# A second layer by seven products of quarter sums instead of eight

## The chip, the cores and the metric

The kernel runs on one core of one Trainium2 chip. The metric is the time of one execution on the device in microseconds; lower is better. Five engines work side by side, each through its own queue in order: TensorE (PE, with its weight loads shown apart as PEld), VectorE (DVE), ScalarE (ACT), GpSimd (POOL) and SyncE (SP, here a queue that only starts DMAs). They meet only through semaphores.

## The reference

An attention over pooled keys and values makes x, 4608 tokens of 512 numbers. Two layers follow, each an expansion to 2048, a function by element, and a product back to 512:

```python
# layer 1                       # layer 2
h = x @ w_in                    h = x @ w_in          # (4608 x 512) @ (512 x 2048)
g = h - np.tanh(h)              g = h if h >= 1, 0 if h <= -1, else (h + 1)**2 / 4
x = g @ w_out                   out = g @ w_out       # (4608 x 2048) @ (2048 x 512)
```

All data are float32. The attention has 8 batches of 576 tokens, 8 heads of 64.

## The kernel before, in words

Every large product is made from float32 numbers cut in two fp32r parts, hi (the number rounded by an ACT copy) and lo (the rest, by a DVE or POOL subtraction). A product is hi x hi + lo x hi + hi x lo, three matmuls.

The kernel walks over 18 blocks of 512 tokens (`NB` = 9 blocks in each layer, TOK = 4608, NT = 512), and in a block over the 16 chunks f of 128 columns of h (`FC`). One pair of block and chunk is a step s; there are 288. A step has two parts on PE. `form_h` (L480) makes h for one chunk: 4 pieces of the inner dimension by 3 terms, 12 matmuls of 128x128 weights by 512 columns, into one of two PSUM banks `h_ps`. `add_y` (L498) multiplies g of the step before last (LAG = 2) with `w_out` and adds to the four banks `y_ps`, another 12 matmuls; in layer 2 g is the weight and w_out the moving side, so that the output comes with tokens in the partitions. Between the two, ACT and DVE form g (`form_h` L747 and L631, `split_g` L758 and L642): for layer 2 ACT computes relu(h/2 + 1/2), DVE min(r, 1) x r and then the max with h, ACT rounds it to `g_hi`, DVE subtracts to `g_lo`.

Layer 1 writes its result, transposed, to `x2_scratch` in DRAM; layer 2 reads it in pieces of 128x512 (`split_x2`, L369, L741, L625). Each layer's weights stay in SBUF as hi and lo (`wi_hi`, `wi_lo`, `wo_hi`, `wo_lo`); layer 2's replace layer 1's chunk by chunk in the last block of layer 1 (`split_w_in`, `split_w_out`). POOL's only part in that is wi_lo (L806) and the DMAs that store results (L817).

The order is written out by hand: the list `order` names stages, filled slot by slot from `side` (L143 to L192) and the loop at L250, and every engine walks that list and runs the stages that it has a part in. The attention of layer 1's blocks is laid between the steps of the block before. No stage of layer 2 has PE wait for a neighbour of the same step: with two banks and a lag of two steps there is a whole step between a bank's last matmul and its reuse.

Of the kernel before, what the change touches and what calls it, by code (L numbers as in the profile page):

```python
# [9 lines left out]
def build(nc, q, k, v, w1_in, w1_out, w2_in, w2_out, x2_scratch, out):  # L10
# [18 lines left out]
    STEPS = 2 * NB * FC  # L29
# [8 lines left out]
    with ctx:  # L38
# [3 lines left out]
        def sem(name):  # L42
# [3 lines left out]
        wi_hi, wi_lo = (sb(n, [P, FC, KC, P], f32r) for n in ("wi_hi", "wi_lo"))  # L46
        wo_hi, wo_lo = (sb(n, [P, FC, DM], f32r) for n in ("wo_hi", "wo_lo"))
        x_hi, x_lo = (sb(n, [P, 2, KC, NT], f32r) for n in ("x_hi", "x_lo"))
        g_hi, g_lo = (sb(n, [P, 2, NT], f32r) for n in ("g_hi", "g_lo"))
        act_buf = sb("act_buf", [P, 2, NT])  # L50
        y_buf = sb("y_buf", [P, 4, NT])
        ring = sb("ring", [P, RING, NT])
        v_pool = sb("v_pool", [SP, 2, H * D])
        kT = sb("kT", [P, 2, PAIRS, 2, SP])
        y_flat = y_buf[:, :, :].rearrange("p m n -> p (m n)")


        pT = [sb("pT", [P, 2, NT])[:, :, :], y_buf[:, 0:2, :], act_buf[:, :, :]]


        pair_pT = y_flat.rearrange("p (h n) -> p h n", h=H)

        prob = [sb("prob", [P, H, SP])[:, :, :],
                y_flat[:, 2 * NT:2 * NT + H * SP].rearrange("p (h s) -> p h s", h=H),
                kT[:, 1, :, :, :].rearrange("p m i s -> p (m i) s")]

        k_pool = prob[0].rearrange("p h s -> p (h s)")[0:SP, 0:H * D]
        row_max, row_sum = (sb(n, [P, 2, H]) for n in ("row_max", "row_sum"))
        ident = sb("ident", [P, P])
        half = sb("half", [P, 2])  # L70

# [38 lines left out]
        s_y_out = [sem(f"s_y_out{i}") for i in range(4)]  # L110

# [67 lines left out]
        for layer in range(2):  # L179
            for f in range(FC):  # L180
                if layer == 0:
                    if f >= W_AHEAD:
                        at(2 * (f - W_AHEAD) + 6, "split_w_in", 0, f)
                    if f >= 3:
                        at(2 * (f - 3) + 5, "split_w_out", 0, f)
                else:
                    s = (NB - 1) * FC + f
                    at(2 * s + 3, "split_w_in", 1, f)
                    at(2 * (s + LAG) + 2, "split_w_out", 1, f)
        for n in range(NB, 2 * NB):  # L190
            for m in range(KC):
                at(2 * FC * (n - 1) + 8 * m + 5, "split_x2", n, m)  # L192
# [57 lines left out]
        for slot in range(2 * (STEPS + LAG)):  # L250
# [23 lines left out]
        def put(stage, args, consumed, transfers=1, spare=None):  # L274
# [8 lines left out]
        for stage, args in order:  # L283
            if stage == "pool_k":
                b, h = args
                put(stage, args, (s_kp, b * H + h + 1), spare=h if b < 2 and h < KC else None)
            elif stage == "pool_v":
# [5 lines left out]
                put(stage, args, (s_vp[by], v_count[by]), spare=h - KC if b == 1 and h >= KC else None)  # L293
            elif stage == "transpose_q":
                put(stage, args, (s_qT_ps, args[0] + 1), transfers=len(tile_halves(args[0])))
            elif stage == "split_w_in":
                put(stage, args, (s_wi_lo, args[0] * FC + args[1] + 1))
            elif stage == "split_w_out":
                put(stage, args, (s_wo_lo, args[0] * FC + args[1] + 1))
            elif stage == "split_x2":  # L300
                put(stage, args, (s_x_lo, TILES + (args[0] - NB) * KC + args[1] + 1))
# [14 lines left out]
        def x_pieces(n):  # L316
            return TPB * (n + 1) if n < NB else TILES + KC * (n - NB + 1)
# [3 lines left out]
        def sync_program(e):  # L321
# [47 lines left out]
            def split_x2(n, m):  # L369
                i, _, consumed = place["split_x2", (n, m)]  # L370
                buf = free(i, consumed)
                e.wait_ge(stored[m], 16 * (n - NB + 1))
                e.dma_start(buf, x2_scratch[m * P:(m + 1) * P, (n - NB) * NT:(n - NB + 1) * NT]).then_inc(loaded[i], 16)

# [3 lines left out]
            def add_y(s):  # L378
                n, f = divmod(s, FC)
                if n < 2 * NB - 1 or f < FC - 1:  # L380
                    return
                for m in range(4):
                    e.wait_ge(s_y_out[m], n + 1)
                    t0 = (n % NB) * NT
                    e.dma_start(out[t0 + m * P:t0 + (m + 1) * P, :], y_buf[:, m, :]).then_inc(stored_last[m], 16)

            part = {"pool_k": pool_k, "pool_v": pool_v, "transpose_q": transpose_q, "load_q": load_q, "split_w_in": split_w_in,
                    "split_w_out": split_w_out, "split_x2": split_x2, "narrow_ring": narrow_ring, "add_y": add_y}
# [3 lines left out]
            for m in range(4):  # L392
                e.wait_ge(stored_last[m], 16)
# [3 lines left out]
        def tensor_program(e):  # L397
# [82 lines left out]
            def form_h(s):  # L480
                n, f = divmod(s, FC)
                layer, bank = n // NB, h_ps[s % 2]
                if f == 0:
                    e.wait_ge(s_x_hi, x_pieces(n))
                if n % NB == 0:
                    e.wait_ge(s_wi_lo, layer * FC + f + 1)
# [11 lines left out]
            def add_y(s):  # L498
                n, f = divmod(s, FC)
                layer, first, last = n // NB, f == 0, f == FC - 1  # L500
                e.wait_ge(s_g_lo, s + 1)
                if n % NB == 0:
                    e.wait_ge(s_wo_lo, layer * FC + f + 1)
                hi, lo = g_hi[:, s % 2, :], g_lo[:, s % 2, :]
                for m in range(4):
# [3 lines left out]
                    if layer == 0:  # L509
                        e.matmul(y_ps[m], wo_hi[:, f, part], hi, start=first, stop=False)  # L510
                        e.matmul(y_ps[m], wo_hi[:, f, part], lo, start=False, stop=False)  # L511
                        i = e.matmul(y_ps[m], wo_lo[:, f, part], hi, start=False, stop=last)  # L512
                    else:
                        e.matmul(y_ps[m], hi[:, part], wo_hi[:, f, :], start=first, stop=False)  # L514
                        e.matmul(y_ps[m], lo[:, part], wo_hi[:, f, :], start=False, stop=False)  # L515
                        i = e.matmul(y_ps[m], hi[:, part], wo_lo[:, f, :], start=False, stop=last)  # L516
                    if last:
                        i.then_inc(s_y_bank, 1)
                    elif m == 3:
                        i.then_inc(s_y, 1)  # L520

# [4 lines left out]
            for stage, args in order:  # L526
                if stage in part:
                    part[stage](*args)

        def vector_program(e):
# [92 lines left out]
            def split_x2(n, m):  # L625
                slot = place["split_x2", (n, m)][0]
                e.wait_ge(s_x_hi, TILES + (n - NB) * KC + m + 1)
                e.tensor_tensor(x_lo[:, n % 2, m, :], buffer_of(slot), x_hi[:, n % 2, m, :].bitcast(f32),
                                ALU.subtract).then_inc(s_x_lo, 1)

            def form_h(s):  # L631
                n = s // FC
                bank, buf = h_ps[s % 2], act_buf[:, s % 2, :]
                e.wait_ge(s_t, s + 1)
                if n < NB:
                    e.tensor_tensor(buf, bank, buf, ALU.subtract).then_inc(s_g, 1)  # L636
                else:
                    e.scalar_tensor_tensor(buf, buf, 1.0, buf, ALU.min, ALU.mult).then_inc(s_q2, 1)  # L638
                    e.wait_ge(s_q2, s + 1 - NB * FC)
                    e.tensor_tensor(buf, bank, buf, ALU.max).then_inc(s_g, 1)  # L640
# [17 lines left out]

            part = {"pool_k": pool_k, "pool_v": pool_v, "clear_kT": clear_kT, "shuffle_q": shuffle_q,
# [201 lines left out]
```

## Time and profile before

| | us |
|---|---|
| median of 3 runs | 1732.11 |
| lowest, highest | 1728.32, 1732.16 |
| profiled execution | 1729.8 |
| its span, first to last instruction | 1728.0 |
| PE busy | 1701.4 |
| DVE, ACT, POOL busy | 795.6, 483.6, 188.6 |

PE is the matmuls; a matmul's record includes the time until its results have drained, so that records overlap and the distance from start to start is the pace. PEld is the weight load before each matmul. Idle time of an engine counts only where the engine is on the chain that ends last.

### The profile page before, as it was taken

What the parts mean: (1) busy time and instruction counts of PE and PEld (TensorE: products, weight loads), DVE (VectorE), ACT (ScalarE), POOL (GpSimd) and SP (SyncE); (2) the same over time, 40 slices, a digit from 0 to 9 for tenths busy, and PEclk for the clock granted to TensorE, in tenths of its full rate; (3) what the DMA queues carried; (4) which work ended last, traced back from release to release, by engine and by line L of the source; (5) the groups of instructions that cost most, each with busy time, mean ns of one, the idle gap of its engine ahead of it and who ended that gap; (6) DMA issues with size and microseconds to landing.
All of it is one profiled execution on the core that took longest, in us unless ns stands there. A gap on an engine that the chain in (4) does not pass through costs nothing.

```text
span 1728.0 us, 20475 instructions
## 1 busy us (share of the span) xinstructions
PE 1701.4 (98%) x8088; PEld 1401.1 (81%) x8088; DVE 795.6 (46%) x1212; ACT 483.6 (28%) x843; POOL 188.6 (11%) x292
## 2 busy tenths in 40 slices
PE   7999999999999999999999999999999999999999
PEld 6787887888878878788888888888888888888887
DVE  8555445455364454634444343434343443434333
ACT  3342222222222222222244222222222222222222
POOL 5412102012030020300022000000000000000000
PEclk9999999999999999999999999999999999999999
DMA  5432122021121111211043000000000010100000
GB/s 163 115 84 73 27 56 48 7 62 43 33 66 37 33 42 37 68 31 43 23 118 116 25 29 21 25 25 19 30 19 31 16 34 13 37 6 25 1 25 25
DMA packets 120192, 74.76 MB, mean 43 GB/s; under 512 B 80928, under 2 KB 97312, under 8 KB 120096
## 3 DMA queue, kind: packets, MB, share of 16 engines
q1 hardware_dynamic: 114656, 55.62, 12.9%
q0 software_dynamic: 5440, 17.83, 2.7%
q8 instruction: 64, 1.05, 0.3%
q14 instruction: 32, 0.26, 0.1%
HBM read 54.53 MB, written 18.87 MB: 42 GB/s over the span
## 4 chain that ended last, share of the span: by engine, by line
PE 93%; DVE 4%; DMA 1%; ACT 0%; issue 0%; SPq 0%; POOL 0%; DVEq 0%
PE h_ps L490 15%; PE h_ps L491 15%; PE h_ps L495 15%; PE y_banks L514 8%; PE y_banks L516 8%; PE y_banks L515 8%; PE y_banks L510 7%; PE y_banks L511 7%; PE y_banks L512 7%; DVE prob L540 3%; PE a_banks L436 2%; PE a_banks L474 2%; PE a_banks L445 1%; DMA ring<-in_k 1%; DMA ring<-in_q 1%
## 5 line engine op out<-in xcount | busy, mean ns | idle before, releaser
L490 PE MATMUL h_ps<-x_hi,wi_hi 128*128 128x512 f32 x1152 | 453.3, 393 | 0.0
L491 PE MATMUL h_ps<-x_hi,wi_lo 128*128 128x512 f32 x1152 | 449.3, 390 | 0.0
L638 DVE SCALAR_TENSOR_TENSOR act_buf<-act_buf 128x512 f32<-128x512 f32 x144 | 99.6, 692 | 459.5 <-ACT act_buf L756 459.5
L495 PE MATMUL h_ps<-x_lo,wi_hi 128*128 128x512 f32 x1152 | 308.1, 389 | 0.0
L636 DVE TENSOR_TENSOR act_buf<-h_ps,act_buf 128x512 f32<-128x512 f32 x144 | 99.4, 690 | 361.3 <-ACT act_buf L754 361.3
L756 ACT ACTIVATE act_buf<-h_ps,half 128x512 f32<-128x512 f32 x144 | 99.4, 690 | 574.7 <-PE h_ps L495 574.7
L490 PEld LDWEIGHTS h_ps<-x_hi,wi_hi 128*128 128x128 f32 x1152 | 216.8, 188 | 45.2 <-issue 1.1
L495 PEld LDWEIGHTS h_ps<-x_lo,wi_hi 128*128 128x128 f32 x1152 | 216.3, 188 | 45.4
L491 PEld LDWEIGHTS h_ps<-x_hi,wi_lo 128*128 128x128 f32 x1152 | 216.8, 188 | 44.2
L510 PE MATMUL y_banks<-g_hi,wo_hi 128*128 128x512 f32 x576 | 229.9, 399 | 0.0
L511 PE MATMUL y_banks<-g_lo,wo_hi 128*128 128x512 f32 x576 | 225.0, 391 | 0.0
L512 PE MATMUL y_banks<-g_hi,wo_lo 128*128 128x512 f32 x576 | 224.9, 390 | 0.0
L514 PE MATMUL y_banks<-wo_hi,g_hi 128*128 128x512 f32 x576 | 224.2, 389 | 0.1
L516 PE MATMUL y_banks<-wo_lo,g_hi 128*128 128x512 f32 x576 | 224.1, 389 | 0.0
L515 PE MATMUL y_banks<-wo_hi,g_lo 128*128 128x512 f32 x576 | 224.1, 389 | 0.0
L754 ACT ACTIVATE act_buf<-h_ps 128x512 f32<-128x512 f32 x144 | 86.0, 597 | 446.4 <-PE h_ps L495 446.4
L645 DVE TENSOR_TENSOR g_lo<-act_buf,g_hi 128x512 fp32r<-128x512 f32 x288 | 199.8, 694 | 0.7 <-ACT g_hi L762 0.7
L762 ACT ACTIVATE g_hi<-act_buf 128x512 fp32r<-128x512 f32 x288 | 179.5, 623 | 1.6 <-PE y_banks L516 1.6
L510 PEld LDWEIGHTS y_banks<-g_hi,wo_hi 128*128 128x128 f32 x576 | 108.5, 188 | 25.7 <-issue 4.5
L512 PEld LDWEIGHTS y_banks<-g_hi,wo_lo 128*128 128x128 f32 x576 | 108.4, 188 | 23.3
L514 PEld LDWEIGHTS y_banks<-wo_hi,g_hi 128*128 128x128 f32 x576 | 108.1, 188 | 22.9 <-DVE g_lo L645 0.5
L515 PEld LDWEIGHTS y_banks<-wo_hi,g_lo 128*128 128x128 f32 x576 | 108.2, 188 | 22.5
(96 smaller groups left out, 1253.6 us busy)
## 6 DMA issues: line engine op xcount, KB each, us to landing
x_scratch<-y_buf POOLq DMA_DIRECT2D x36, 256.0 KB, 2.9
ring<-x_scratch SPq DMA_DIRECT2D x36, 256.0 KB
ring<-in_v SPq DMA_DIRECT2D x60, 144.0 KB
ring<-in_moe_w_in SPq DMA_DIRECT2D x32, 256.0 KB
ring<-in_moe_w_out SPq DMA_DIRECT2D x32, 256.0 KB
out_y<-y_buf POOLq DMA_DIRECT2D x32, 256.0 KB, 2.6
ring<-in_k SPq DMA_DIRECT2D x56, 144.0 KB
ring<-in_q SPq DMA_DIRECT2D x496, 16.0 KB
```

What stands on the lines that cost most here:

```text
L490: e.matmul(bank, wi_hi[:, f, c, :], x_hi[:, n % 2, c, :], start=c == 0, stop=False)
L491: e.matmul(bank, wi_lo[:, f, c, :], x_hi[:, n % 2, c, :], start=False, stop=False)
L495: i = e.matmul(bank, wi_hi[:, f, c, :], x_lo[:, n % 2, c, :], start=False, stop=c == KC - 1)
L510: e.matmul(y_ps[m], wo_hi[:, f, part], hi, start=first, stop=False)
L511: e.matmul(y_ps[m], wo_hi[:, f, part], lo, start=False, stop=False)
L512: i = e.matmul(y_ps[m], wo_lo[:, f, part], hi, start=False, stop=last)
L514: e.matmul(y_ps[m], hi[:, part], wo_hi[:, f, :], start=first, stop=False)
L515: e.matmul(y_ps[m], lo[:, part], wo_hi[:, f, :], start=False, stop=False)
L516: i = e.matmul(y_ps[m], hi[:, part], wo_lo[:, f, :], start=False, stop=last)
L638: e.scalar_tensor_tensor(buf, buf, 1.0, buf, ALU.min, ALU.mult).then_inc(s_q2, 1)
L645: e.tensor_tensor(lo, buf, hi.bitcast(f32), ALU.subtract).then_inc(s_g_lo, 1)
L762: e.activation(g_hi[:, s % 2, :], act_buf[:, s % 2, :], ACT.Copy).then_inc(s_g_hi, 1)
```

## The change

Layer 1 is as before. Layer 2 takes blocks of 768 tokens, two halves of `HN` = 384 (`SB2` = 6 blocks), and pairs the chunks f and f + 8 (`GP` = 8 pairs); one block and pair is a group, 48 in all. For a group, h is a product of a 2x2 arrangement of quarters: two token halves, two halves of the inner dimension, two chunks. It is formed by seven products of sums of quarters, after Strassen and Winograd, in place of eight products of quarters. A product has 6 matmuls of 384 columns (2 inner pieces, 3 terms). Two PSUM banks take them in turn: products 0, 2, 5, 6 in `h_ps[0]`, products 1, 3, 4 in `h_ps[1]`. They add up there, and between products the running sums are read out: ACT copies product 0 to `p1`, DVE forms u2, u3, h21, h22, h12 by adding a bank and an SBUF tile, and h11 is read in the bank. The four results pass through relu, min-multiply, max, rounding and rest as before, now 384 columns wide, and each is used in 9 matmuls of g as weight by 512 columns of w_out; the 36 of a group stand between the next group's products.

Seven sums of x (`c_hi`, `c_lo`) are formed for each block, from a load of 1.5 MB: some are plain quarters, others differences t1 to t4 that POOL computes. The seven weight sums of each pair are formed in block 0 by POOL and ACT (POOL: 3 sums, one difference and 7 rests a group, each 256 columns), saved to DRAM (256 KB each), and loaded again in blocks 1 to 5 into a ring of 10 slots. SBUF is one arena in which these tiles lie over tiles that layer 1 no longer needs.

```diff
+            def product(g, r):                                  # TensorE
+                i = R7 * g + r
+                sblk, j = divmod(g, GP)
+                if sblk == 0:
+                    e.wait_ge(s_w2_lo, i + 1)
+                else:
+                    e.wait_ge(w_in_slot[i % WSLOTS], 16 * loads_until(i))
...
+                if r == 0:
+                    e.wait_ge(*((s_h12, g) if g else (s_g, STEPS - 1)))
+                elif r == 1:
+                    e.wait_ge(*((s_h21, g) if g else (s_g, STEPS)))
+                elif r == 2:
+                    e.wait_ge(s_p1, g + 1)
+                elif r == 3:
+                    e.wait_ge(s_u2, g + 1)
+                elif r == 4:
+                    e.wait_ge(s_u3, g + 1)
+                elif r == 5:
+                    e.wait_ge(s_act, 4 * g + 1)
+                else:
+                    e.wait_ge(s_h22, g + 1)
+                bank, w = h_ps[0 if r in IN_A else 1][:, 0:HN], slot_of(i)
+                opens = r in (0, 1, 5)
+                for c in range(2):
+                    e.matmul(bank, w[:, 0, c, :], c_hi[:, r, c, :], start=opens and c == 0, stop=False, skip_group_check=True)
+                    e.matmul(bank, w[:, 1, c, :], c_hi[:, r, c, :], start=False, stop=False, skip_group_check=True)
+                for c in range(2):
+                    done = e.matmul(bank, w[:, 0, c, :], c_lo[:, r, c, :], start=False, stop=c == 1, skip_group_check=True)
+                done.then_inc(s_prod, 1)
...
+            product(0, 0)
+            product(0, 1)
+            add_y(STEPS - 2)
+            product(0, 2)
+            add_y(STEPS - 1)
+            for r in range(3, R7):
+                product(0, r)
+            for g in range(1, GROUPS):
+                product(g, 0)
+                product(g, 1)
+                add_y2(g - 1, 0, 4)
+                product(g, 2)
+                add_y2(g - 1, 4, 8)
+                product(g, 3)
+                add_y2(g - 1, 8, 17)
+                product(g, 4)
+                add_y2(g - 1, 17, 26)
+                product(g, 5)
+                add_y2(g - 1, 26, 32)
+                product(g, 6)
+                add_y2(g - 1, 32, 36)
+            add_y2(GROUPS - 1, 0, 36)
...
+            def activate(g, k):                                 # VectorE
+                n = 4 * g + k + 1
+                h = (h_ps[0][:, 0:HN], h21[:, :], h22[:, :], h12[:, :])[k]
+                e.wait_ge(s_r, n)
+                e.scalar_tensor_tensor(r2[:, k, :], r2[:, k, :], 1.0, r2[:, k, :], ALU.min, ALU.mult).then_inc(s_rr, 1)
+                e.wait_ge(s_rr, n)
+                e.tensor_tensor(r2[:, k, :], h, r2[:, k, :], ALU.max).then_inc(s_act, 1)
...
+            for g in range(GROUPS):
+                sblk, j = divmod(g, GP)
+                ends = j == GP - 1 and sblk + 1 < SB2
+                form_u2(g)
+                if g == 0:
+                    add_y(STEPS - 1)
+                else:
+                    rest_of_g(g - 1, 3)
+                if ends:
+                    x_sum(sblk + 1, 0)
+                activate(g, 0)
+                form_u3(g)
+                rest_of_g(g, 0)
+                if ends:
+                    x_sum(sblk + 1, 1)
+                form_h21(g)
+                activate(g, 1)
+                if ends:
+                    x_sum(sblk + 1, 2)
+                form_h22(g)
+                rest_of_g(g, 1)
+                if g == 0:
+                    split_w_out(1, FC - 2)
+                    split_w_out(1, FC - 1)
+                activate(g, 2)
+                form_h12(g)
+                rest_of_g(g, 2)
+                activate(g, 3)
...
+            for g in range(GROUPS):                             # ScalarE
+                sblk, j = divmod(g, GP)
+                ends, sums = j == GP - 1 and sblk + 1 < SB2, g + 1 < GP
+                keep_p1(g)
+                if j == 0 and sblk:
+                    x_sum(sblk, 6)
+                if g == 0:
+                    add_y(STEPS - 1)
+                else:
+                    round_g(g - 1, 3)
+                if j == 1 and sblk:
+                    store_y2(sblk - 1, 1)
+                if ends:
+                    x_sum(sblk + 1, 0)
+                ramp(g, 0)
...
+                round_g(g, 1)
+                if j == 0 and sblk:
+                    store_y2(sblk - 1, 0)
+                if sums:
+                    w_sum(R7 * (g + 1) + 5)
+                if ends:
+                    x_sum(sblk + 1, 4)
+                ramp(g, 2)
+                if sums:
+                    w_sum(R7 * (g + 1) + 6)
+                if g == 0:
+                    split_w_out(1, FC - 2)
+                    split_w_out(1, FC - 1)
+                round_g(g, 2)
+                if ends:
+                    x_sum(sblk + 1, 5)
+                ramp(g, 3)
...
+            for g in range(GROUPS):                             # GpSimd
+                sblk, j = divmod(g, GP)
+                if g + 1 < GP:
+                    w_sums(g + 1)
+                    for r in range(R7):
+                        w_rest(R7 * (g + 1) + r)
+                if j == 0 and sblk:
+                    for r in (4, 5, 6):
+                        x_sum(sblk, r)
+                    store_y2(sblk - 1, 0)
+                if j == 1 and sblk:
+                    store_y2(sblk - 1, 1)
+                if j == GP - 2 and sblk + 1 < SB2:
+                    form_t(sblk + 1, 1)
+                    form_t(sblk + 1, 2)
+                    form_t(sblk + 1, 3)
+                if j == GP - 1 and sblk + 1 < SB2:
+                    x_sum(sblk + 1, 3)
```

POOL's `x_sum` for product 4 forms t4 first, and that waits for DVE's c_lo of product 1. `ramp`, `round_g` and `rest_of_g` are the relu, the rounding and the subtraction of before. The weight loads wait only for the product ten places earlier.

## Rows read from the trace of the kernel before

**Rows 1.** The page, parts 1 and 2: busy time, and granted clock by slice.
```profile
PE 1701.4 (98%) x8088; PEld 1401.1 (81%) x8088; DVE 795.6 (46%) x1212; ACT 483.6 (28%) x843; POOL 188.6 (11%) x292
...
PEclk9999999999999999999999999999999999999999
```

**Rows 2.** The page, part 4: the chain that ended last, by engine.
```profile
PE 93%; DVE 4%; DMA 1%; ACT 0%; issue 0%; SPq 0%; POOL 0%; DVEq 0%
```

**Rows 3.** Busy time by stretch: us, PE, PEld, DVE, ACT, POOL, clock, DMA share, GB/s.
```profile
860.00:943.00 83.00, 83.00 (x368) 68.73 (x367) 36.68 (x51) 36.23 (x64) 22.07 (x19) 1.00 0.41 119
945.00:1728.00 783.00, 779.61 (x3439) 644.88 (x3437) 315.56 (x483) 200.33 (x338) 19.28 (x36) 1.00 0.07 23
```

**Rows 4.** The chain in order of time, 1380 to 1420: start us, us, what.
```profile
1399.73 0.91 PE h_ps L495 x4
1405.17 0.91 PE h_ps L495 x4
```

**Rows 5.** Timeline of layer 2: start us, us, engine, line, out<-in, shapes.
```profile
1400.47 0.39 PE L514 MATMUL y_banks<-wo_hi,g_hi 128*128 128x512 f32 x1
1400.47 0.19 PEld L515 LDWEIGHTS y_banks<-wo_hi,g_lo 128*128 128x128 f32 x1
1400.70 0.39 PE L515 MATMUL y_banks<-wo_hi,g_lo 128*128 128x512 f32 x1
```

**Rows 6.** Timeline of PE and PEld where matmuls are short.
```profile
27.20 1.03 PEld L436 LDWEIGHTS a_banks<-kT,pT 128*128 128x128 f32 x8 [0.17 <-issue]
...
30.30 2.35 PE L400 MATMUL h_ps<-ident 128*128 128x256 bf16 x20
```

**Rows 7.** Groups by line and shape: busy us, mean ns, idle before.
```profile
L490 PEld LDWEIGHTS h_ps<-x_hi,wi_hi 128*128 128x128 f32 x1152 | 216.8, 188 | 45.2 <-issue 1.1
...
L762 ACT ACTIVATE g_hi<-act_buf 128x512 fp32r<-128x512 f32 x288 | 179.5, 623 | 1.6 <-PE y_banks L516 1.6
...
L640 DVE TENSOR_TENSOR act_buf<-h_ps,act_buf 128x512 f32<-128x512 f32 x144 | 99.5, 691 | 4.9
...
L756 ACT ACTIVATE act_buf<-h_ps,half 128x512 f32<-128x512 f32 x144 | 99.4, 690 | 574.7 <-PE h_ps L495 574.7
...
L806 POOL TENSOR_TENSOR wi_lo<-ring,wi_hi 128x512 fp32r<-128x512 f32 x32 | 44.1, 1379 | 203.1 <-ACT wi_hi L731 203.0
...
L571 DVE TENSOR_TENSOR prob<-a_banks,row_max 128x576 f32<-128x576 f32 x34 | 25.8, 757 | 1.2
...
L797 POOL TENSOR_TENSOR ring<-ring 72x256 f32<-72x256 f32 x58 | 47.6, 821 | 249.1 <-DMA ring<-in_v 248.9
```

**Rows 8.** Timeline where PE hands over to ACT, and ACT to DVE.
```profile
1399.79 0.84 PE L495 MATMUL h_ps<-x_lo,wi_hi 128*128 128x512 f32 x3
...
1400.67 0.69 ACT L756 ACTIVATE act_buf<-h_ps,half 128x512 f32<-128x512 f32 x1 [4.23 <-PE h_ps L495]
...
1401.39 0.69 DVE L638 SCALAR_TENSOR_TENSOR act_buf<-act_buf 128x512 f32<-128x512 f32 x1 [3.43 <-ACT act_buf L756]
```

**Rows 9.** Timeline of DVE and POOL where they meet, and PE after DVE.
```profile
19.28 1.00 DVE L583 TENSOR_TENSOR prob<-prob,row_sum 128x576 f32<-128x576 f32 x1
19.74 0.85 POOL L799 TENSOR_TENSOR ring<-ring 72x128 f32<-72x128 f32 x1
...
20.33 0.41 PE L445 MATMUL a_banks<-ident,prob 128*72 128x128 f32 x2 [0.28 <-DVE prob L583]
...
70.84 1.30 POOL L806 TENSOR_TENSOR wi_lo<-ring,wi_hi 128x512 fp32r<-128x512 f32 x1 [3.02 <-ACT wi_hi L731]
71.28 0.69 DVE L636 TENSOR_TENSOR act_buf<-h_ps,act_buf 128x512 f32<-128x512 f32 x1 [1.67 <-ACT act_buf L754]
...
929.11 1.35 POOL L806 TENSOR_TENSOR wi_lo<-ring,wi_hi 128x512 fp32r<-128x512 f32 x1 [4.09 <-ACT wi_hi L731]
929.58 1.43 DVE L628 TENSOR_TENSOR x_lo<-ring,x_hi 128x512 fp32r<-128x512 f32 x1 [0.27 <-ACT x_hi L745]
```

**Rows 10.** DMA issues: KB each, median us to landing.
```profile
x_scratch<-y_buf POOLq DMA_DIRECT2D x36, 256.0 KB, 2.9
```

More of the change, by code:

```diff
@@ L249, in build @@
         then("narrow_ring")
-        for slot in range(2 * (STEPS + LAG)):
+        for slot in range(2 * STEPS + 1):
             for stage, args in side.get(slot, []):
@@ L272, in build, with settle @@
         turn, size = 0, RING
-        def put(stage, args, consumed, transfers=1, spare=None):
+        def settle(stage, args, consumed, transfers=1, spare=None):
             nonlocal turn
@@ L281, in put @@
             tenant[i] = consumed
-        for stage, args in order:
+        for stage, args in order + [("split_w_out", (1, f)) for f in (FC - 2, FC - 1)]:
             if stage == "pool_k":
                 b, h = args
-                put(stage, args, (s_kp, b * H + h + 1), spare=h if b < 2 and h < KC else None)
+                settle(stage, args, (s_kp, b * H + h + 1), spare=h if b < 2 and h < KC else None)
             elif stage == "pool_v":
@@ L508, in add_y @@
                     part = slice(m * P, (m + 1) * P)
[L509 to L516, printed above, removed]
+                    e.matmul(y_ps[m], wo_hi[:, f, part], hi, start=first, stop=False)
+                    e.matmul(y_ps[m], wo_hi[:, f, part], lo, start=False, stop=False)
+                    i = e.matmul(y_ps[m], wo_lo[:, f, part], hi, start=False, stop=last)
                     if last:
@@ new lines, in form_u3, with form_h21, form_h22 @@
+            def form_u3(g):
+                e.wait_ge(s_prod, R7 * g + 4)
+                e.tensor_tensor(u3[:, :], h_ps[1][:, 0:HN], p1[:, :], ALU.add).then_inc(s_u3, 1)
+            def form_h21(g):
+                e.wait_ge(s_prod, R7 * g + 5)
+                e.tensor_tensor(h21[:, :], h_ps[1][:, 0:HN], p1[:, :], ALU.add).then_inc(s_h21, 1)
+            def form_h22(g):
+                e.wait_ge(s_prod, R7 * g + 6)
+                e.wait_ge(s_u3, g + 1)
+                e.tensor_tensor(h22[:, :], h_ps[0][:, 0:HN], u3[:, :], ALU.add).then_inc(s_h22, 1)
@@ new lines, in x_sum @@
+            def x_sum(sblk, r):
+                if r == 1:
+                    form_t(sblk, 1)
+                    form_t(sblk, 2)
+                elif r == 3 and sblk == 0:
+                    form_t(sblk, 3)
+                elif r == 4:
+                    form_t(sblk, 4)
+                if r < 3:
+                    return
+                e.wait_ge(s_c_hi, R7 * sblk + r + 1)
+                e.tensor_tensor(c_lo[:, r, :, :], sum_of(sblk, r), c_hi[:, r, :, :].bitcast(f32),
+                                ALU.subtract).then_inc(s_c_lo["gpsimd"], 1)
@@ L820, in gpsimd_program, with store_y2 @@
+            def store_y2(sblk, half_t):
+                for m in range(TC):
+                    n = 2 * TC * sblk + TC * half_t + m
+                    t0 = (2 * sblk + half_t) * HN + m * P
+                    e.wait_ge(s_y2_out, n + 1)
+                    e.dma_start(out[t0:t0 + P, :], y_buf[:, n % 4, :]).then_inc(out_done[n % 4], 16)
+            part = {"pool_v": pool_v, "split_w_in": split_w_in, "add_y": add_y, "x_sum": x_sum, "w_sums": w_sums,
+                    "w_sum": w_rest}
             e.memset(ident[:, :], 0.0).then_inc(s_ones, 1)
```

410 lines of the change are left out of this document (329 added, 81 removed).

## The prediction

> **What bounds the kernel now.** I read the page first: TensorE is busy 98% of the span with its clock granted in full [rows 1], and the chain of waits that ended last is PE for 93% [rows 2]. Then the stretches: the layer that changes lies from about 945 us to the end, and there PE is busy for 779.6 of 783.0 us, DVE, ACT and POOL for 316, 200 and 19 [rows 3]. So there a microsecond of PE is a microsecond of the kernel, and anything that makes PE wait is new. The chain gives the pace: step after step of 24 matmuls is 5.44 us apart [rows 4], 226.7 ns per matmul of 512 columns, each behind a weight load of its own [rows 5].
>
> **What the change takes from PE.** A group is 768 tokens by two chunks of h; there are 48. Before, its h took 36 matmuls of 512 columns; now it takes 7 products of 6 matmuls of 384 columns, 42 of them. The second matmul keeps its 36. So 48 x 36 x 226.7 ns = 391.7 us are replaced by 2016 matmuls of an untimed kind. 512 columns at 2.4 GHz are 213.3 ns; the rows show 226.7, 13.3 more. If that excess is per matmul, 384 columns cost 160 + 13.3 = 173.3 ns; if it grows with the columns, 170.0. A load is recorded as 188 ns [rows 7] but follows its neighbour after 0.12 us where the matmuls are shorter (8 loads in 1.03 us) [rows 6], so it is hidden below 173 too; were it not, 188 ns would be the price, and if nothing shrank, 226.7. I take 173.3, nearest to the rows of the same kind: 349.4 us, a gain of **42.3 us** (49.0 at 170.0; 12.7 at 188; a loss of 65.3 at 226.7).
>
> The Trainium skill ("TensorE: Matmul & The Clock Gate", section "Back-to-back issue gap") gives a warm gap of columns / 2.4 + 2.5 ns: 215.8 for 512, which this trace contradicts (226.7), and 162.5 for 384; by it the gain would be an estimated 64.1 us.
>
> **What must now hand over within a group.** A group is 42 x 0.1733 + 36 x 0.2267 = 15.44 us of PE. Counted from its product 0, with the 4, 4, 9, 9, 6 and 4 y matmuls laid between, products 1 to 6 start at 1.04, 2.99, 4.94, 8.02, 11.10 and 13.50. Before, h waited for nobody nearby; now the partial sums live in two banks, and products wait for DVE and ACT. Durations for 384 columns from [rows 7]: DVE 691 ns at 512 and 757 at 576 give 0.56 us; the ACT ramp (690 at 512) 0.58, ACT copies 0.50; for 768 columns DVE 0.95, ACT 0.87, POOL (1379 at 512, 821 at 256) 1.9. A result is usable 0.2 us after the last matmul's slot (0.39 us of record against 0.227 of pace, then 0.04 until ACT starts); ACT to DVE is 0.03, DVE to PE 0.05 [rows 8, 9].
>
> Plain groups (31: those with no weight sums, no block change). Let E be the end of product 5. h22 is formed at E+0.76, its ramp ends at E+1.38, the two DVE steps at E+2.57, form_h12, queued behind them, at E+3.16; product 6 ended in time. PE has six y matmuls, product 6 and four y matmuls to do, 1.36 + 1.04 + 0.91 = 3.31 us. The next product 0 needs h12 at 3.21: 0.1 to spare. I put 2 us on all 31 together (0 to 0.2 us each).
>
> **What POOL does to DVE.** A DVE operation with two SBUF inputs that starts while POOL runs a tensor_tensor does not run beside it: L628 took 1.43 us and ended 0.55 us after POOL's L806. L636, whose one input is in PSUM, took its usual 0.69 beside POOL. And POOL waits in turn (L799 took 0.85 and ended 0.31 after L583) [rows 9]. Of a group's 17 DVE operations 11 have two SBUF inputs (the min-multiply, the max but for k=0, rest_of_g). Before, POOL was nearly empty in this layer; now it forms weight sums in block 0 and x sums around each change of block, in pieces of 0.8 and 1.9 us. By the order written in the loops, in microseconds from the group's start:
>
> - Last group of a block (5 of them; "ends"). POOL's c_lo of product 3 is ready to start at 7.9 us, DVE's c_lo 1 holds it to 8.6, so it runs to 10.5, and form_t 4 to about 12.5 to 13.0. DVE's activate k=1 (ready 10.5) loses its max to that until 13.4, c_lo 2 follows to 14.4, and only then form_h22, 15.0 instead of 12.9: product 6 starts 1.5 us late. Now ACT's x_sum 4 lets POOL's next 1.9 us piece start at 14.9; rest_of_g k=1 ends at 17.3, activate k=2 at 18.5, h12 at 19.0. Product 0 of the next block starts at 19.1, not 15.44: 3.7 us each, 18.5 in all.
> - First group of blocks 1 to 5: POOL's c_lo 5 and c_lo 6 hold activate k=3 to 5.6 us, u2 to 6.2, product 3 is 1.3 late; later store_y2's three ACT copies (0.6 each) stand before ramp k=2 and cost 0.9: 2.2 each, 11 in all.
> - Blocks 1 to 4: form_t 1 to 3, 5.7 us of POOL in one run, start when the 1.5 MB of x land, in a phase I can't fix. They cost up to 5 us over the tail of a group, nothing over its start; 1.5 each, 6 in all.
> - Block 0, groups 1 to 6: 11 POOL pieces of 0.8 us, 8.8 of 15.4 us. Two of them fall on the tail (activate k=2 and its max end about 15.7, h12 16.3): 0.9 each, 5.4 in all.
> - Group 0 has no y matmuls of its own to fill the waits: form_u3 is queued behind activate k=0, which waits for ACT's copies of the last y (product 4 is 2 us late), product 6 waits 2 for h22, and before activate k=2 DVE stands at two split_w_out that ACT reaches only after ramp k=2: 4 more. 8.4 in all.
>
> Together 51.3 us of new PE waits. From below: without POOL's part 12.9 remain (group 0's 8.4 and 5 x 0.9 for the ACT copies). From above: if PE waited out all of POOL's x pieces (4 differences and 4 rests at each of 5 changes of block, 1.9 each) 76 more, 89.
>
> **What I cost at nothing.** 280 weight loads of 256 KB, 7 a group, are 1.84 MB in 15.4 us, 119 GB/s; exactly that ran in 860 to 943 us at 41% of the DMA engines, with PE busy for 83.0 of 83 us [rows 3]. A slot comes free ten products ahead, some 20 us, against 2.9 us to land 256 KB [rows 10]; SP has only these, the raw loads and x. A 1.5 MB load of x ahead of them adds about 5 us by the same share, still covered. Were that cover gone, each product would wait for its load. POOL's out stores are as many bytes as before. The last y copies and stores lie behind the last matmul as before. Nothing of the clock changes: no wait above is long, and it was granted in full after busier interruptions in layer 1 [rows 1].
>
> **Sum.** -42.3 + 51.3 = +9.0 us. On the profiled execution (1729.8 us; span 1728.0) 1738.8; the median of the three runs stands 2.3 above that execution, so **1741 us**.
>
> **The rivals.**
> 1. POOL's hold is absorbed. It is faster: the mechanism is the order of product and y matmuls on PE, which gives every wait 1 to 4 us of y work first. For it: DVE has 9.5 us of work in 15.4, and early in a group there is slack of 1 to 3 us. Against it: the tail has 0.1. It decides once the waits total less than 42.3 us; with 12.9 the change is -29.4, **1703**.
> 2. The weight load sets the pace of 384 columns, 188 ns. For it: load and matmul alternate one to one, and no row has fp32r matmuls this short. Against: loads 0.12 us apart. Gain 12.7, waits 51.3: +38.6, **1771**.
> 3. The 13.3 ns belong to 512 fp32r columns and go with shorter ones. For it: 20 warm-up matmuls of 256 bf16 columns take 2.35 us (0.30 of it the last one's record), 108 ns each, 1.3 above their columns [rows 6]. Against: another type, another load. At 161.3 ns the gain is 66.5: -66.5 + 51.3 = -15.2, **1717**. The skill's figure above points the same way.
> 4. Weight sums and x sums hold DVE worse than the walk says: PE stands still for every x piece, 89 us of waits, +46.7, **1779**. For it: the pieces come in runs, up to three without a pause. Against: early in a group PE has other work.
> That the change doesn't do what it says (fewer columns on PE) I exclude from the counts in the code.
>
> **How the numbers follow.** My forecast 0.50 (own range 1725 to 1762), rival 1 0.27, rival 2 0.10, rival 3 0.08, rival 4 0.05. A change under 0.3% (5.2 us) is what a measurement of this kernel can't tell from none. Faster: 0.24 of rival 1, 0.06 of rival 3, 0.03 of my own low edge, 0.33. Same: 0.14 of mine, 0.03 and 0.02 of the two, 0.19. Slower: 0.33 of mine and rivals 2 and 4, 0.48. The range runs from just above rival 1's full gain to rivals 2 and 4: 1704 to 1771.
>
> **What would show it.** Start to start of the new product's matmuls: 0.173 us (0.188 for rival 2, 0.161 for rival 3). A plain group of 15.4 to 15.6 us. PE idle time put down to DVE's h12, h22 and u2, some 8 us per change of block, with DVE's min-multiply and rest_of_g at 1 to 2 us beside POOL there and 0.56 elsewhere; were these long and PE still gapless, rival 1 is right. PE waiting for a DMA of weights would refute the part costed at nothing. The prediction is wrong if the pace is not within 170 to 175 ns, or if the waits add up to less than 40 us.

## The result, and the profile after

The changed kernel takes **1763.2 us** (median of 4 runs, 1760.6 to 1764.8) against 1730.2 for the kernel before on the same chip: ratio 1.019, 95% interval [1.018, 1.021], slower by 33 us. Forecast were 1741 us with slower at 0.48. Direction and range held; the size did not.

The profiled execution took 1760.6 us with a span of 1758.5. The page's rows for busy time, granted clock and the chain of waits (after; compare [rows 1, 2]):

```profile
PE 1688.2 (96%) x8376; PEld 1431.1 (81%) x8376; DVE 991.3 (56%) x1560; ACT 574.2 (33%) x1051; POOL 342.7 (19%) x416
...
PEclk9999999999999999999998999999999999999999
...
PE 82%; DVE 10%; issue 3%; ACT 2%; DMA 1%; POOL 0%; SPq 0%; ACTq 0%; DVEq 0%; POOLq 0%
```

PE has 13 us less to do, but the chain now runs 10% of the span through DVE, and one slice of the granted clock is lower. By stretches (after; columns as in [rows 3]; the first two lines are block 0 from the last 5.5 us of its first group on, and block 1):

```profile
956.00:1081.00 125.00, 113.75 (x546) 99.61 (x547) 89.36 (x128) 53.78 (x115) 72.57 (x73) 0.96 0.45 156
1081.00:1213.00 132.00, 127.13 (x625) 112.03 (x625) 84.69 (x140) 47.02 (x86) 19.46 (x14) 1.00 0.45 136
...
1748.00:1758.00 10.00, 0.38 (x2) 0.00 (x0) 0.00 (x0) 0.93 (x2) 1.57 (x3) 0.78 0.21 79
```

Layer 2 before was gapless [rows 3]; now PE stands for 5 us in a block of 132, and 10 us pass at the end with no matmul in them. What PE waited for in layer 2 (after: us in total, times, longest):

```profile
PE h_ps L662 <- DVE h L873: 25.0, 21, 5.8
PE h_ps L662 <- DVE h L868: 4.6, 7, 1.3
PE h_ps L662 <- POOL w_ring L1234: 3.4, 1, 3.4
PE h_ps L662 <- DVE u L855: 3.0, 6, 0.5
```

L873 forms h12, L868 h22, L855 one of the u. None is a wait for a DMA. The length of each group, from its first matmul to the next one's, worked out from the starts of PE's matmuls:

```
after    0      1      2      3      4      5      6      7
block 0  24.49  17.96  16.25  16.25  16.25  16.25  16.25  20.32
block 1  16.93  18.44  15.74  15.75  15.75  15.73  15.73  17.89
block 3  16.93  19.52  17.33  15.73  15.73  15.73  15.73  17.89
```

(Block 2 is like block 1, and block 4 like block 3. In block 5 every group behind the first takes 15.73 or 15.74 us.) A group with nothing beside it is 15.73 us. The excess stands where POOL works: block 0, the last group of a block, and the first two or three of the next.

Layer 2's first product starts 1.6 us later than its first matmul did before (layer 1 is unchanged; it varies by some 4 us between the runs below). From there to the last matmul are 811.4 us against 789.4, and from the last matmul to the end 10.1 against 3.3. 1.6 + 22.0 + 6.8 = 30.4 us, the difference of the spans.

**The end.** The last store, the last piece of the chain in order of time, after:

```profile
1749.31 0.54 POOL out_y L1242
```

The last store is issued by 1749.85 and seen as landed at 1752.0. Then one instruction is left on the record, the drain that closes POOL's program: 1752.28 to 1758.22, 5.94 us. Before, SP had the last four stores (issues of the kernel before: KB each, us to landing), and nothing of that kind stood at the end:

```profile
out_y<-y_buf POOLq DMA_DIRECT2D x32, 256.0 KB, 2.6
...
out_y<-y_buf SPq DMA_DIRECT2D x4, 256.0 KB, 2.0
```

**POOL's hold on DVE.** Groups by line and shape from 1081 to 1700, after (busy us, mean ns; columns as in [rows 7]):

```profile
L879 DVE SCALAR_TENSOR_TENSOR r<-r 128x384 f32<-128x384 f32 x150 | 104.4, 696 | 90.2 <-ACT r L1064 87.1
...
L881 DVE TENSOR_TENSOR r<-h,r 128x384 f32<-128x384 f32 x112 | 76.2, 680 | 3.9
L881 DVE TENSOR_TENSOR r<-h_ps,r 128x384 f32<-128x384 f32 x38 | 21.2, 558 | 1.3
...
L1195 POOL TENSOR_TENSOR c_lo<-x_raw,c_hi 128x768 fp32r<-128x768 f32 x10 | 22.2, 2223 | 358.3 <-ACT c_hi L1032 358.2
```

The same line L881 is 558 ns on average where one input is in PSUM, and 680 where both are in SBUF. In the last group of block 0, DVE, then POOL, then PE:

```profile
1072.83 0.95 DVE L879 SCALAR_TENSOR_TENSOR r<-r 128x384 f32<-128x384 f32 x1 [0.69 <-ACT r L1064]
1073.81 2.08 DVE L881 TENSOR_TENSOR r<-h,r 128x384 f32<-128x384 f32 x1
1075.82 0.94 DVE L849 TENSOR_TENSOR c_lo<-x_raw,c_hi 128x768 fp32r<-128x768 f32 x1
1076.69 0.54 DVE L868 TENSOR_TENSOR h<-h_ps,u 128x384 f32<-128x384 f32 x1
...
1077.92 1.90 DVE L879 SCALAR_TENSOR_TENSOR r<-r 128x384 f32<-128x384 f32 x1 [0.22 <-ACT r L1064]
```
```profile
1071.01 2.36 POOL L1195 TENSOR_TENSOR c_lo<-x_raw,c_hi 128x768 fp32r<-128x768 f32 x1 [3.72 <-ACT c_hi L1032]
1073.32 2.16 POOL L1215 TENSOR_TENSOR t_mid<-x_raw,t_mid 128x768 f32<-128x768 f32 x1
1077.26 2.14 POOL L1195 TENSOR_TENSOR c_lo<-t_mid,c_hi 128x768 fp32r<-128x768 f32 x1 [1.78 <-ACT c_hi L1032]
```
```profile
1077.38 0.41 PE L662 MATMUL h_ps<-c_hi,w_ring 128*128 128x384 f32 x1 [1.30 <-DVE h L868]
...
1081.02 0.41 PE L662 MATMUL h_ps<-c_hi,w_ring 128*128 128x384 f32 x1 [1.44 <-DVE h L873]
```

The max (L881) starts at 1073.81 and ends at 1075.89, 0.41 us after POOL's t4 (1075.48); h22, queued behind it and c_lo, is late, and PE waits 1.30. Then POOL's next rest holds L879 to 1079.82, h12 comes late, and PE waits 1.44. The Trainium skill ("SBUF — State Buffer", section "Who interferes with whom") says that a DVE instruction with two SBUF inputs and a GpSimd instruction that reads SBUF exclude each other, the second to start being blocked until the first is done; these rows agree, 2.08 us beside POOL's 2.16.

**The clock.** In block 3, POOL's three differences fell on the tail of group 1, and PE waited 3.61 us. Behind that (PE, after):

```profile
1380.77 0.41 PE L662 MATMUL h_ps<-c_hi,w_ring 128*128 128x384 f32 x1 [3.61 <-DVE h L873]
1381.02 0.33 PE L663 MATMUL h_ps<-c_hi,w_ring 128*128 128x384 f32 x1
1381.19 0.34 PE L662 MATMUL h_ps<-c_hi,w_ring 128*128 128x384 f32 x1
...
1382.12 0.52 PE L662 MATMUL h_ps<-c_hi,w_ring 128*128 128x384 f32 x1
1382.44 0.52 PE L663 MATMUL h_ps<-c_hi,w_ring 128*128 128x384 f32 x1
```

Start to start goes from 0.17 to 0.32 us: the granted clock is at its lower level, 1.2 GHz, for 3.4 us from 1381.6, and the group that follows takes 17.33 us in place of 15.73. The same happens at 1514.7, at the end of a wait of 3.07 us. The longest stretch is in groups 0 and 1, 10.24 us from 955.0. PE's two longest waits there, and the stretch (after; columns as in [rows 3]):

```profile
954.11 0.41 PE L662 MATMUL h_ps<-c_hi,w_ring 128*128 128x384 f32 x1 [3.44 <-POOL w_ring L1234]
...
961.48 0.66 PE L662 MATMUL h_ps<-c_hi,w_ring 128*128 128x384 f32 x1 [5.83 <-DVE h L873]
```
```profile
955.00:965.20 10.20, 4.37 (x15) 3.89 (x14) 6.03 (x8) 3.44 (x7) 4.70 (x6) 0.50 0.68 244
```

The clock fell 0.9 us after the wait of 3.44 us had ended and before the wait of 5.83 us began (at 955.65), so the longer wait did not bring it about. PE worked for only 4.37 us of the stretch; at half the pace that is an estimated 2.2 us lost.

**The pace.** The y matmuls behind the last product (PE, after):

```profile
1739.11 0.39 PE L692 MATMUL a_banks<-wo_lo,g_hi 128*128 128x512 f32 x1
1739.34 0.40 PE L688 MATMUL a_banks<-wo_hi,g_hi 128*128 128x512 f32 x1
1739.57 0.40 PE L690 MATMUL a_banks<-wo_hi,g_lo 128*128 128x512 f32 x1
1739.81 0.39 PE L692 MATMUL a_banks<-wo_lo,g_hi 128*128 128x512 f32 x1
```

The first matmuls of 512 columns behind those of 384 stand 0.23 to 0.24 us apart, where the kernel before has 226.7 ns throughout [rows 5]. The table in experiment 5 has the means.

### The profile page after: what moved, and what is told of

Its sections match the earlier page's. It is cut to its first block, busy times and chain, and to the rows that moved or that the text cites. A ratio compares the mean times of both kernels' runs of the same rounds, so it can differ in the third digit from the quotient of the medians.

```text
span 1758.5 us, 22744 instructions
## 1 busy us (share of the span) xinstructions
PE 1688.2 (96%) x8376; PEld 1431.1 (81%) x8376; DVE 991.3 (56%) x1560; ACT 574.2 (33%) x1051; POOL 342.7 (19%) x416
## 4 chain that ended last, share of the span: by engine, by line
PE 82%; DVE 10%; issue 3%; ACT 2%; DMA 1%; POOL 0%; SPq 0%; ACTq 0%; DVEq 0%; POOLq 0%
PE y_banks L626 7%; PE h_ps L607 7%; PE y_banks L628 7%; PE h_ps L608 7%; PE y_banks L627 7%; PE h_ps L612 7%; PE h_ps L662 6%; PE h_ps L663 6%; PE h_ps L665 6%; PE y_banks L688 4%; PE y_banks L690 4%; PE y_banks L692 4%; DVE r L879 3%; DVE prob L738 2%; PE a_banks L553 2%
## 5 line engine op out<-in xcount | busy, mean ns | idle before, releaser
L662 PE MATMUL h_ps<-c_hi,w_ring 128*128 128x384 f32 x672 | 231.9, 345 | 38.1 <-DVE h L873 25.0
L607 PE MATMUL h_ps<-x_hi,wi_hi 128*128 128x512 f32 x576 | 229.4, 398 | 0.0
L663 PE MATMUL h_ps<-c_hi,w_ring 128*128 128x384 f32 x672 | 228.5, 340 | 0.0
L608 PE MATMUL h_ps<-x_hi,wi_lo 128*128 128x512 f32 x576 | 225.5, 392 | 0.0
L879 DVE SCALAR_TENSOR_TENSOR r<-r 128x384 f32<-128x384 f32 x192 | 135.8, 707 | 110.7 <-ACT r L1064 107.1
L662 PEld LDWEIGHTS h_ps<-c_hi,w_ring 128*128 128x128 f32 x672 | 127.4, 190 | 68.6 <-issue 54.8
L665 PE MATMUL h_ps<-c_lo,w_ring 128*128 128x384 f32 x672 | 173.3, 339 | 0.0
L1071 ACT ACTIVATE g_hi<-r 128x384 fp32r<-128x384 f32 x192 | 100.7, 525 | 207.2 <-DVE r L881 198.5
L612 PE MATMUL h_ps<-x_lo,wi_hi 128*128 128x512 f32 x576 | 154.2, 390 | 0.0
L1064 ACT ACTIVATE r<-h,half 128x384 f32<-128x384 f32 x144 | 88.8, 616 | 175.6 <-DVE h L863 150.1
L663 PEld LDWEIGHTS h_ps<-c_hi,w_ring 128*128 128x128 f32 x672 | 127.8, 190 | 9.4
L607 PEld LDWEIGHTS h_ps<-x_hi,wi_hi 128*128 128x128 f32 x576 | 108.8, 189 | 22.7 <-issue 1.1
```

What stands on the lines that cost most here:

```text
L607: e.matmul(bank, wi_hi[:, f, c, :], x_hi[:, n % 2, c, :], start=c == 0, stop=False)
L608: e.matmul(bank, wi_lo[:, f, c, :], x_hi[:, n % 2, c, :], start=False, stop=False)
L612: i = e.matmul(bank, wi_hi[:, f, c, :], x_lo[:, n % 2, c, :], start=False, stop=c == KC - 1)
L662: e.matmul(bank, w[:, 0, c, :], c_hi[:, r, c, :], start=opens and c == 0, stop=False, skip_group_check=True)
L663: e.matmul(bank, w[:, 1, c, :], c_hi[:, r, c, :], start=False, stop=False, skip_group_check=True)
L665: done = e.matmul(bank, w[:, 0, c, :], c_lo[:, r, c, :], start=False, stop=c == 1, skip_group_check=True)
```

## The experiments

Each comparison is with the kernel before, run on the same chip beside it: the first four with 1732.4 us, the last two with 1731.0. The changed kernel's 1763.2 us were measured beside 1730.2 for the kernel before, so a gain given against them carries some 2 us of scatter; where a gain is small, the traces are compared by stretches. The theory: POOL's hold on DVE makes most of the new waits, and what is missing from the forecast lies in the last stores and in PE's pace. The rivals: DVE and ACT are simply too late with their own work, or the hand-over of weights is.

**1. The last six stores by SP.**

```diff
             store_y2(SB2 - 1, 0)      # gone from POOL
             store_y2(SB2 - 1, 1)
+            for n in range(2 * TC * (SB2 - 1), 2 * TC * SB2):          # SP
+                e.wait_ge(s_y2_out, n + 1)
+                e.dma_start(out[n * P:(n + 1) * P, :], y_buf[:, n % 4, :]).then_inc(out_last[n % 4], 16)
```

> The last block's six output stores are issued by SP instead of POOL; all else is the changed kernel (1763.2). Theory (the end is long because POOL's queue must land its own last stores and then drains for 5.9 us): last matmul to end falls from 10.1 to about 3.3 us, as before the change; time 1756 to 1757. Rival (the end is that long for whoever stores last, or the drain lasts from the program's end in any case): 1761 to 1763.

Measured: 1754.5 us, ratio 1.014 [1.012, 1.016], 1.5 below the expected range; from last matmul to end 3.18 us in place of 10.08, as expected. The last piece of its chain, ACT's copy of the last y:

```profile
1748.29 0.60 ACT y_buf L1098
```

The stores' issue and POOL's closing drain are off the path: 6.9 us of the trace. The median fell by 8.7; the 1.8 beyond that lies within the two kernels' scatter.

**2. POOL's sums of x made 8 columns wide in blocks 1 to 5.**

```diff
+                w = slice(0, 8 if sblk else HN)
-                e.tensor_tensor(c_lo[:, r, :, :], sum_of(sblk, r), c_hi[:, r, :, :].bitcast(f32),
+                e.tensor_tensor(c_lo[:, r, :, w], sum_of(sblk, r)[:, :, w], c_hi[:, r, :, w].bitcast(f32),
...             # the differences t1 to t4 likewise
```

> POOL's x pieces (t1 to t4 and the rests of products 3 to 6) for blocks 1 to 5 are done on 8 of 384 columns (t1 of block 1 whole), so most of these sums are left out; number and order of all instructions stay. Theory (POOL's hold on DVE's two-input operations makes the waits around a change of block): groups with form_t 1 to 3 fall to about 15.7 us, the last group of a block from 17.9 to about 16.3, the first from 16.9 to about 16.3; some 26 to 30 us in all, time 1733 to 1738. Rival (DVE's own extra rests and ACT's x_sum copies in front of the ramps make the waits): last and first groups stay within 0.5 us of 17.9 and 16.9, and only the middle ones gain: 1748 to 1755.

Measured: 1729.8 us, ratio 0.999 [0.998, 1.000], 33.5 us less than the changed kernel and 3 below the theory's range. In the traces, 31.5 of them lie between the first product and the last matmul; some 3 of these are the two stretches of half clock in blocks 3 and 4, which did not occur. Last groups of a block take 15.73 us (20.32 and 17.89 before this edit), first groups 16.14 (16.93), second and third 15.73 to 15.75 (up to 19.52). DVE in the same stretch:

```profile
L879 DVE SCALAR_TENSOR_TENSOR r<-r 128x384 f32<-128x384 f32 x157 | 87.7, 558 | 102.6 <-ACT r L1064 98.6
...
L881 DVE TENSOR_TENSOR r<-h,r 128x384 f32<-128x384 f32 x117 | 65.4, 559 | 4.1
...
L881 DVE TENSOR_TENSOR r<-h_ps,r 128x384 f32<-128x384 f32 x40 | 22.3, 557 | 1.4
```

Both forms of L881 are now alike. DVE and ACT still did all their x work here, so being late with their own work explains only the 0.4 us that is left in each first group; that rival falls. Nor did PE wait for POOL's sums of x themselves: the one wait of the changed kernel's layer 2 that is put down to POOL is for a weight sum (L1234). What PE paid for was the time that POOL's pieces held DVE.

**3. POOL's weight sums made 8 columns wide** (each group's but the first's).

```diff
+                w = slice(0, 8 if g else P)
-                raw, one, two = w_raw[g % 2], w_sum[:, 0, :, :], w_sum[:, 1, :, :]
+                raw, one, two = w_raw[g % 2][:, :, :, w], w_sum[:, 0, :, w], w_sum[:, 1, :, w]
...             # the rests of the sums from the eleventh on likewise
```

> POOL's weight pieces of block 0, from the second pair on, are done on 8 of 128 columns (rests from the 11th on), so most of these sums are left out. Theory: groups 2 to 6 fall from 16.25 to 15.75 us, group 0 and 1 gain 3 to 4 us together; 5 to 7 us in all, 1756 to 1758. Rival (the 0.5 us of these groups come from ACT's weight copies before the ramps): 16.2 us stay, 1760 to 1763.

Measured: 1757.4 us, ratio 1.016 [1.013, 1.018]. Groups 2 to 6 take 15.73 us in place of 16.25: the weight sums cost 0.5 us in each. The time is in the theory's range. Group 0 fell from 24.49 to 22.06, and 8.5 of its 10.7 us of waits stayed (PE, 930 to 985):

```profile
PE h_ps L662 <- DVE h L873: 4.9, 1, 4.9
PE h_ps L662 <- DVE h L868: 2.2, 1, 2.2
PE h_ps L662 <- DVE u L859: 1.4, 1, 1.4
```

So group 0 is mostly not a matter of the weight sums; experiments 4 and 6 change its order.

**4. The two last `split_w_out` moved from group 0 to group 2**, on DVE and ACT.

```diff
+                if g == 2:
+                    split_w_out(1, FC - 2)
+                    split_w_out(1, FC - 1)
-                if g == 0:
-                    split_w_out(1, FC - 2)
-                    split_w_out(1, FC - 1)
```

> The last two w_out chunks are split in group 2, behind rest_of_g of k=0, instead of in group 0 ahead of activate k=2. Theory (DVE standing at them keeps h12, and PE stops 6.2 us, after which the clock is granted at half for 10 us): product 0 of group 1 waits under 2.5 us and the clock stays in full after it; 5 to 8 us in all, 1755 to 1758. Rival (h12 is late in any case, since POOL holds DVE there): under 2 us, 1761 to 1763.

Measured: 1757.6 us, ratio 1.016 [1.013, 1.018]. The waits in the same stretch:

```profile
PE h_ps L662 <- POOL w_ring L1234: 3.5, 1, 3.5
PE h_ps L662 <- DVE u L859: 1.4, 1, 1.4
PE h_ps L662 <- DVE h L873: 1.3, 2, 0.9
```

The wait for h12 is nearly gone (5.8 to 0.9), and group 0 is 4.2 us shorter, but group 1 took 1 us more and the clock still fell for 10.24 us, from 951.1. The expectation had the half clock follow the wait for h12, which the rows above do not bear out: there it fell before that wait. Here it fell in the wait of 3.5 us for product 6, which is left (a weight rest and h22, queued behind activate k=1, end together there). The time is in the theory's range, but only half of the theory held; in experiment 6, where both waits are gone, the clock stays in full. Nor are the 5.6 us by which the median fell all the edit's: from the first product to the last matmul this trace is only 1.9 us shorter. Groups 0 and 1 gained 3.2 together, and POOL's differences for the next block happened to fall worse (half clock in blocks 1, 2 and 4).

**5. Two widths in the kernel before**: 10 of the 12 h matmuls of a step of layer 2 cut to 384 columns.

```diff
+                short = slice(0, 384 if layer else NT)
-                    e.matmul(bank, wi_lo[:, f, c, :], x_hi[:, n % 2, c, :], start=False, stop=False)
+                    e.matmul(bank[:, short], wi_lo[:, f, c, :], x_hi[:, n % 2, c, short], start=False, stop=False)
...             # hi x hi but for the first, lo x hi but for the last, likewise
```

> The kernel before, where in the second layer 10 of the 12 h matmuls of each step take 384 columns in place of 512 (left out: the last 128 columns of most h terms of that layer). Nothing else runs there that the kernel before did not run: no weight streaming, no sums on POOL. It tests why the y matmuls of the changed kernel cost 231 ns in place of 226.7. Theory A, the mixture itself: some ten 512-column matmuls that follow 384-column ones cost about 231 ns, and the 384-column ones about 175: a step of 10 x 175 + 14 x 231 = 4.98 us, 144 steps, and a time of about 1732 - 144 x (5.44 - 4.98) = 1666 us. Rival B, the traffic of the changed kernel (weights streamed, POOL, DVE): here the steps go at 10 x 173.3 + 14 x 226.7 = 4.91 us, about 1655 us, the 512-column matmuls at 226.7 ns.

Measured: 1665.3 us, ratio 0.962 [0.961, 0.964]; a step is 4.973 us (median) where the steady paces give 4.907. Mean ns from the start of the n-th matmul of a run of one width to the next of that width:

```
n                         1      2      3      4      5      6      7      8      9     10
512 columns, after       229.3  233.3  235.8  224.5  230.8  235.8  228.3  232.5
512 columns, this one    229.1  233.3  235.8  224.2  230.8  235.8  228.3  232.5  230.8  226.6
384 columns, after       173.1  176.0  175.4  177.4  174.3  173.4  173.3  173.3  173.3  173.3
384 columns, this one    170.9  175.0  177.5  185.0  175.9  181.7  173.3  173.3  173.4
```

The 512-column sequence repeats to 0.3 ns in a kernel without weight streaming and without POOL's sums in that layer: theory A. Both widths settle, at 226.7 and 173.3 ns; what costs is the change from one to the other. Rows of this kernel, where the run of 512 is longer:

```profile
1205.35 0.39 PE L519 MATMUL y_banks<-wo_lo,g_hi 128*128 128x512 f32 x1
1205.58 0.39 PE L517 MATMUL y_banks<-wo_hi,g_hi 128*128 128x512 f32 x1
1205.80 0.39 PE L518 MATMUL y_banks<-wo_hi,g_lo 128*128 128x512 f32 x1
```

Why the pace swings so after a change of width stays open.

**6. All causes out together**: edit 1 and edit 4; in group 0 form_u3 ahead of activate k=0, and h22 and h12 earlier; ACT's copies of y in first groups behind the ramp of k=2; and the x sums of blocks 1 to 5 on DVE, spread.

```diff
+                if sblk + 1 < SB2 and j in (4, 5, 6):
+                    form_t(sblk + 1, j - 3)                 # DVE; was POOL in one run
...
+                if starts:
+                    x_sum(sblk, 5)                          # DVE; x_sum 3, 4, 6 and form_t 4 likewise
...
-                if j == 0 and sblk:
-                    store_y2(sblk - 1, 0)
                 ...
+                ramp(g, 2)
+                if j == 0 and sblk:                         # ACT
+                    store_y2(sblk - 1, 0)
```

> The changed kernel with every cause found so far taken out together: the last six stores issued by SP (measured -8.7 us), all sums of x of blocks 1 to 5 formed by DVE in place of POOL, spread over groups 4 to 7 and 0 (leaving POOL's x work out gave -33.5), the last two splits of the output weights moved from group 0 to group 2, and in group 0 DVE's form_u3 ahead of activate k=0 and h22 and h12 earlier (6 to 10 us with the half-clock stretch behind them), and ACT's copies of y behind the ramp of k=2 in first groups. Theory (the waits are POOL's hold and the order on DVE, not a lack of DVE's time): DVE's x work is some 8 pieces of about 1 us a block, 40 us in all, that fit in the 5 to 6 us that DVE has free in each group, so PE gains most of it: 1763 - 7 - 9 - 30 = 1717, between 1712 and 1724, faster than the kernel before by 0.5 to 1%. Rival (DVE's time: what POOL did has to be paid by DVE, and the change-of-block groups stay as long as they were): only the stores and group 0 help, about 1745.

Measured: **1712.2 us**, ratio to the kernel before 0.989 [0.988, 0.991], faster by 18.8 us, and by 51.0 than the changed kernel, at the low end of the theory's range. Its stretches (group 0; the rest of block 0; block 1):

```profile
939.00:956.00 17.00, 14.13 (x70) 11.87 (x68) 9.77 (x15) 6.89 (x16) 10.80 (x16) 1.00 0.74 234
956.00:1071.00 115.00, 111.38 (x545) 97.94 (x546) 88.46 (x131) 54.19 (x117) 62.02 (x70) 1.00 0.51 174
1071.00:1197.00 126.00, 126.00 (x626) 112.31 (x625) 83.25 (x148) 47.12 (x87) 3.22 (x6) 1.00 0.48 143
```

From block 1 on PE has no gap at all: every group is 15.72 to 15.75 us. DVE is no busier per block than when POOL had the sums (83.3 us against 84.7): what it took over is what it had lost to POOL's hold. The granted clock stays in full. What is left of the waits is in block 0 (group 0 at 16.64, group 1 at 18.29, five groups at 16.25). Between the traces, the first product to the last matmul is 41.7 us shorter than in the changed kernel: 31.5 by the x sums (experiment 2), 8.3 by group 0 (24.93 in experiment 2 to 16.64) and 2.1 by the 0.4 us that experiment 2 left in each first group, less 0.2 in group 1. The end is 6.9 us shorter, as in experiment 1. The parts add up, but the reordering in group 0 and ACT's later copies were not run by themselves.

## Why the prediction was wrong, point by point

- **What the change takes from PE: 173.3 ns is right as the steady pace**, as is 226.7, and rivals 2 and 3 (188 and 161.3 ns) are out. (The section of the Trainium skill that the prediction set beside rival 3 gives columns / 2.4 + 2.5 ns for an isolated matmul, and not for a stream of loads and matmuls, which this layer is.) But the term "gain 42.3" took each width by itself. With runs of 6 and of 4 to 9 laid in turn, the mean is 175.0 and 231.1 ns: 2016 x 1.7 + 1728 x 4.4 = 11.0 us lost, and the gain is 31.3. A plain group is 15.73, not 15.44, of which less than 0.1 is wait. The y matmuls were counted as unchanged ("keeps its 36"), and no row that the forecast used had the two widths side by side. Shown by experiment 5.
- **"The last y copies and stores lie behind the last matmul as before" is wrong, 6.8 us.** They moved from SP to POOL. The page's issues of before list four stores on SP apart from POOL's 32; the step was put at nothing without that row being read. Shown by experiment 1.
- **The waits, 51.3 us, came out at 53.3** (22.0 from first to last matmul, plus the 42.3, less the 11.0), by the mechanism named. That the sum is so near is in part luck: three terms were 12 us too high, two 14 too low, and 5.3 of the 53.3 are not waits but half clock (below). Last groups of a block: 4.6 and 4 x 2.2 = 13.2 (18.5 forecast); first groups 5 x 1.2 = 6.0 (11); weight sums 5 x 0.5 = 2.6 in groups 2 to 6 (4.5; with group 1, 5.4); plain groups some 2 (2). In the last groups of blocks 1 to 4 only one of DVE's two steps ahead of h22 was held, and product 6 waited 0.3 us there (1.30 in block 0, 1.5 forecast); in the first groups POOL's two rests cost 0.5 (1.3) and ACT's copies 0.4 (0.9). Too low where form_t 1 to 3 fell: 14.9 in the second and third groups of blocks 1 to 4 against 6, and in groups 0 and 1 the rest, 14.6, against 8.4 and 0.9.
- **"Nothing of the clock changes" is wrong.** Group 0's waits for product 6 and for h12, which the walk had as 2 and 4 us, were 3.44 and 5.83, and form_t's in blocks 3 and 4 were 3.61 and 3.07. The clock fell near three of these four: 1.6 us lost in the third group of block 3, 1.5 in that of block 4, and an estimated 2.2 in groups 0 and 1, 5.3 in all. That is part of the two terms that were too low. The reason given, that the clock was granted in full after busier interruptions in layer 1, does not hold either: the slices of [rows 1] are 43 us wide and hide it. In narrower windows of the trace of before, the clock falls in layer 1 at the end of a wait of 2.32 us (PE, then the stretch; columns as in [rows 3]):

```profile
721.30 0.74 PE L411 MATMUL a_banks<-ident,prob 72*128 72x72 f32 x4 [2.32 <-DVE prob L540]
```
```profile
721.00:724.40 3.40, 3.10 (x10) 2.62 (x11) 2.06 (x4) 0.81 (x2) 1.46 (x3) 0.50 0.03 4
```

- **Costed at nothing and right:** the streaming of weights. PE never waited for a load, at 117 GB/s in plain groups.
- Rival 1 (the hold absorbed) fails for this kernel: POOL's hold on x alone is worth 33 us (experiment 2). With the hold removed, experiment 6 reached 1712; rival 1's 1703 and the 11 us of pace that it did not count either are 1714. Rival 4 (PE stands for every x piece, 89 us) fails too: the waits are 53.3.
- Neither sign that the prediction named for being wrong came: the pace is 173.3 to 175.0 ns, and the waits are above 40 us. What failed lay where these signs do not look.

So two steps failed: **the term "gain 42.3"**, which measured 31.3 because each width was priced at its steady pace (11.0), and **the last stores costed at nothing**, which measured 6.8. They are 17.8 of the 24 us between 9 and 33. The rest is 2.0 of waits and half clock, 1.6 of layer 1's scatter, and 2.6 that the medians differ by beyond the profiled runs.

## What to carry to other kernels

When work is laid on an engine that shares with the bound's feeder, price it where the feeder's slack is smallest, not by its sum: 16 us of POOL's sums a block cost 6 to 7 us of PE, and the same sums on DVE, the busier engine, spread over groups, cost none. Read who issues the last stores before writing "as before". And a shorter instruction among longer ones is priced by the mixture, not by each kind alone.

## What the runs showed of the hardware that was not expected

- Where POOL issued the last stores, its program closed with a drain of 5.94 us and the end came 10.1 us after the last matmul (after, experiments 2 to 4); with SP as issuer it came 3.2 to 3.3 us after it (before, experiments 1, 5 and 6).
- fp32r matmuls with a weight load each settled at 226.7 ns (512 columns) and 173.3 (384), but the first nine of 512 behind a run of 384 average 231, the first six of 384 stand between 171 and 185 apart, and the 512's sequence is the same in two kernels.
- A 384-column DVE operation that POOL holds ends 0.41 to 0.42 us after POOL's (1075.89 to 1075.48, 1079.82 to 1079.40); alone it takes 0.56.
- In the changed kernel the granted clock fell to its lower level in or just after PE waits of 3.07 to 3.61 us, for 3.4 us (twice) and 10.24 us. A fall cost about half of the time that PE worked in it: 1.5 to 1.6 us of 3.4, and an estimated 2.2 of 10.24, in most of which PE stood waiting. In the kernel before and in experiment 4 it also fell at waits of 2.32 and 2.61 us, and in the kernel before it did not at waits of 2.62 and 2.75 us.
